# Group sums of three attention units on TensorE and ScalarE in place of VectorE, with half as many products of zeros

**Trace summary.** How to read it: one execution, slowest core, us unless ns; L and a number is a source line. 1 busy time by engine, 2 the same in 40 slices (tenths; PEclk the granted TensorE clock), 3 DMA queues, 4 the chain that set the end, 5 groups by cost and what they waited for, 6 DMA issues and landing times. The chain is left out here.

```text
span 747.9 us, 14948 instructions
## 1 busy us (share of the span) xinstructions
PE 725.4 (97%) x5724; PEld 689.0 (92%) x5724; DVE 576.8 (77%) x860; ACT 379.1 (51%) x868; POOL 315.5 (42%) x349
## 2 busy tenths in 40 slices
PE   8999999999999999999999999999999999999995
PEld 7898989878888889999999999998999998999995
DVE  6877788779676573666949999999777799767766
ACT  4675655645454423433555665654544564455341
POOL 3887133234433453341236466455322445242225
PEclk9999999999999999999999999999999999999999
DMA  8552536586765433212576967698876676867732
GB/s 282 192 201 89 166 94 198 178 269 193 210 206 170 127 106 110 85 58 85 170 292 235 400 236 296 254 383 297 341 265 249 226 279 247 319 222 279 276 110 84
DMA packets 81909, 158.50 MB, mean 212 GB/s; under 512 B 7824, under 2 KB 68240, under 8 KB 75696
## 3 DMA queue, kind: packets, MB, share of 16 engines
q1 hardware_dynamic: 81840, 157.57, 60.5%
HBM read 118.75 MB, written 38.80 MB: 211 GB/s over the span
## 5 line engine op out<-in xcount | busy, mean ns | idle before, releaser
L1394 PE MATMUL mlp_ps<-x_hi,wa_lo 128*128 128x288 f32 (+1 forms) x288 | 101.1, 351 | 3.5 <-DVE h_raw L2056 1.5
L1396 PE MATMUL mlp_ps<-x_hi,wa_hi 128*128 128x288 f32 (+1 forms) x288 | 97.2, 338 | 0.0
L1395 PE MATMUL mlp_ps<-x_lo,wa_hi 128*128 128x288 f32 (+1 forms) x288 | 97.2, 337 | 0.0
L2209 DVE TENSOR_TENSOR h_last_b<-wa_raw,h_last_a 128x384 fp32r<-128x384 f32 x72 | 74.7, 1054 | 1.3 <-ACT h_last_a L1869 0.7
L1582 PE MATMUL att_ps<-h_last_a,wa_hi 128*128 128x384 f32 x192 | 64.5, 336 | 3.0 <-DVE wa_raw L2221 2.4
L1584 PE MATMUL att_ps<-h_last_a,wa_hi 128*128 128x384 f32 x192 | 64.2, 334 | 0.0
L1583 PE MATMUL att_ps<-h_last_b,wa_hi 128*128 128x384 f32 x192 | 64.2, 334 | 0.0
L1394 PEld LDWEIGHTS mlp_ps<-x_hi,wa_lo 128*128 128x128 f32 x288 | 54.0, 188 | 10.0 <-DVE h_raw L2056 1.9
L1143 POOL TENSOR_TENSOR piece<-piece 128x128 f32<-128x128 f32 x64 | 36.5, 591 | 56.0 <-DMA piece<-in_w_out 54.7
L1869 ACT ACTIVATE h_last_a<-wa_raw 128x384 fp32r<-128x384 f32 x96 | 48.6, 520 | 21.0 <-POOL wa_raw L1166 10.5
L1396 PEld LDWEIGHTS mlp_ps<-x_hi,wa_hi 128*128 128x128 f32 x288 | 54.1, 188 | 4.3
(11 more groups left out here) (250 smaller groups left out, 2330.3 us busy)
## 6 DMA issues: line engine op xcount, KB each, us to landing
wa_hi<-w_scratch SPq DMA_DIRECT2D x24, 1792.0 KB, 9.1
u_even<-u_scratch SPq DMA_DIRECT2D x8, 1792.0 KB, 7.3
u_odd<-u_scratch SPq DMA_DIRECT2D x8, 1792.0 KB, 7.1
kq_in<-in_kq_whole SPq DMA_DIRECT2D x12, 608.0 KB, 5.3
w_scratch<-piece_hi SPq DMA_DIRECT2D x16, 448.0 KB, 3.7
w_scratch<-piece_lo SPq DMA_DIRECT2D x16, 448.0 KB, 4.5
u_scratch<-u_even SPq DMA_DIRECT2D x4, 1792.0 KB, 8.2
u_scratch<-u_odd SPq DMA_DIRECT2D x4, 1792.0 KB, 9.2
```

The costliest lines, as they stand in the source:

```text
L1394: nc.tensor.matmul(ps, wlo, xhi, start=(n == 0), stop=False)
L1395: nc.tensor.matmul(ps, whi, xlo, start=False, stop=False)
L1396: last = nc.tensor.matmul(ps, whi, xhi, start=False, stop=(n == len(pairs) - 1))
L2209: nc.vector.tensor_tensor(g_tile(1, quad, n), g_source(quad, n), g_tile(0, quad, n).bitcast(F32), ALU.subtract).then_inc(g_split, 1)
```

**Timings so far.**

| what | before |
|---|---|
| median of 3 runs | 751.11 us (750.88 to 754.6) |
| the profiled execution | 750.55 us |
| its span | 747.9 us |
| TensorE busy | 725.4 us (97%) |
| VectorE busy | 576.8 us (77%) |
| ScalarE busy | 379.1 us (51%) |
| TensorE busy from 0 to 26 us | 22.29 us |
| TensorE busy from 34 to 60 us | 26.00 us |
| granted clock of TensorE | 1.00 in every stretch of the first 60 us |

**Reference program.**

```python
B, H, S, D = q.shape
factor = 4
Sd = S // factor
q_d = q.reshape(B, H, Sd, factor, D).mean(axis=3)
k_d = k.reshape(B, H, Sd, factor, D).mean(axis=3)
v_d = v.reshape(B, H, Sd, factor, D).mean(axis=3)
out_d = sm_attn(q_d, k_d, v_d)
out_up = np.repeat(out_d, factor, axis=2)
# a local attention, |i - j| < factor, is added
x = (out_up + out_local)   # then max(x@w1, x@w2, x@w3) @ w_out, and leaky(x@w_in) @ w_out
```

**Change tried.** The group sums of units 1 to 3 (keys and the front of the queries, 231 groups of four) are no longer reductions on VectorE. TensorE adds the four members of each group by four products with the identity into a bank (`P`), and ScalarE copies the bank to where the sums were (`PC`). Unit 0 and all later sums stay on VectorE. Two blocks of products of zeros, 5 and 6 of them, go.

```diff
     put(0, ...
-        ("Z", 8), ("D", 0), ("D", 1), ("S", 0), ("H", 0), ("K", 0), ("Z", 5), ("E", 0), ("L", 0), ("D", 2), ("G", 0), ("S", 1), ("H", 1), ("K", 1), ("Z", 6), ("E", 1), ("L", 1),
-        ("LR", 2), ("G", 1), ("N", 0), ("NG", 0), ("S", 2), ("H", 2), ("K", 2), ("Z", 2), ("T", 0), ("Z", 3), ("E", 2), ("L", 2), ("D", 3), ("LR", 3), ("WL", 1),
-        ("V", 0), ("A", 0), ("W", 0, 0), ("W", 0, 1), ("LV", 2), ("XH", 0, 0), ("N", 1), ("NG", 1), ("XL", 0, 0), ("S", 3), ("H", 3), ("K", 3), ("Z", 2), ("G", 2), ("T", 1),
+        ("Z", 8), ("D", 0), ("S", 0), ("P", 1), ("H", 0), ("K", 0), ("E", 0), ("PC", 1), ("L", 0), ("G", 0), ("S", 1), ("P", 2), ("H", 1), ("K", 1), ("E", 1), ("PC", 2), ("L", 1),
+        ("LR", 2), ("G", 1), ("N", 0), ("NG", 0), ("S", 2), ("H", 2), ("K", 2), ("Z", 2), ("T", 0), ("Z", 3), ("E", 2), ("L", 2), ("LR", 3), ("WL", 1),
+        ("V", 0), ("P", 3), ("A", 0), ("W", 0, 0), ("W", 0, 1), ("LV", 2), ("XH", 0, 0), ("PC", 3), ("N", 1), ("NG", 1), ("XL", 0, 0), ("S", 3), ("H", 3), ("K", 3), ("Z", 2), ("G", 2), ("T", 1),
         ("Z", 3), ("E", 3), ("L", 3), ("G", 3), ("W", 1, 0), ("N", 2), ("NG", 2), ("V", 1), ("A", 1), ("Z", 8), ("LV", 3), ("WL", 2), ("T", 2), ("XH", 0, 1), ...
+Q_END = SD + sum(PART_GROUPS[FRONT][0])
+        def front_sums(u):
+            return mlp_ps[3][:, 256 * (u % 2):256 * (u % 2) + Q_END]
             def pooled_scores(u):
                 p, part = UNITS[u]
-                pe.wait_ge(sums_ready, u + 1)
+                if 1 <= u < PAIRS:
+                    pe.wait_ge(front_sums_ready, u)
+                else:
+                    pe.wait_ge(sums_ready, u + 1 if u == 0 else u + 2 - PAIRS)
+            def front_group_sums(u):
+                pe.wait_ge(kq_loaded[u % PAIRS], 16)
+                pe.wait_ge(pool_step, 3)
+                groups = kq_of(u)[:, 0:FACTOR * Q_END].rearrange("p (a f) -> p f a", f=FACTOR)
+                for f in range(FACTOR):
+                    last = nc.tensor.matmul(front_sums(u), ident[:, :], groups[:, f], start=(f == 0), stop=(f == FACTOR - 1))
+                last.then_inc(front_summed, 1)
+            def front_sums_copy(u):
+                act.wait_ge(front_summed, u)
+                nc.scalar.activation(kq_sum[:, u, 0:Q_END], front_sums(u), ACT.Copy).then_inc(front_sums_ready, 1)
```

More of the change, by code:

```diff
@@ L633, in build @@
         sums_ready = sem("sums_ready")
+        front_summed = sem("front_summed")
+        front_sums_ready = sem("front_sums_ready")
         masked = sem("masked")
@@ L1498, in _ @@
                     zeros(item[1])
+                elif item[0] == "P":
+                    front_group_sums(item[1])
                 elif item[0] == "T":
@@ L1814, in _ @@
                     local_exps(item[1])
+                elif item[0] == "PC":
+                    front_sums_copy(item[1])
                 elif item[0] == "NG":
@@ L1922, in group_sums @@
                     dve.wait_ge(att_done, JOB["sg1", p] + 1)
-                q_end = SD + sum(PART_GROUPS[FRONT][0])
-                lo, hi = {WHOLE: (0, KQ_SUM), FRONT: (0, q_end), BACK: (q_end, 2 * SD)}[part]
+                lo, hi = {WHOLE: (0, KQ_SUM), FRONT: (0, Q_END), BACK: (Q_END, 2 * SD)}[part]
                 src = kq_of(p)[:, FACTOR * lo:FACTOR * hi]
```

**Predicted.** A dependence chain through TensorE, VectorE and ScalarE bounds the first 26 us, TensorE the rest. The early 0.9 us is lost by unit 3; 1.1 us later, perhaps less 0.2, was summed as about +0.8: 751.9 us, range 750.0 to 753.2.

**Outcome.** Run time went up by 0.63%.

The change made the kernel slower by 0.63%: the ratio to the kernel before is 1.0063, 95% interval 1.0045 to 1.008. That is 4.7 us of 751, with 3.4 to 6.0 us by the interval. The ratio is not the quotient of the two medians, which are 4.4 us apart.

What follows compares the result with a forecast made beforehand.

Steps and rivals of the forecast that it cites:

- the price of an identity product: On TensorE, eight records of 231 columns per unit were estimated at 1.8 us, from twelve of 128 in about 1.6 us.
- VectorE's gain: On VectorE, without pair 1's reduction of about 1.1 us, unit 0's maxima were to come about 0.9 us earlier.
- The path through ScalarE: Unit 3's scores wait for ScalarE's copy behind two weight roundings and the x_hi rounding; unit 1's transposes start 1.1 us later.
- How a front delay reaches the end: After the front part, later work passes the 1.1 us delay on, perhaps less 0.2 us in later waits.

**Why the prediction was wrong.**

The forecast was 751.9 us, with a range of 750.0 to 753.2; 755.38 us was measured. The main cause of the outcome: the identity products that form the group sums read their streamed operand with a stride of 16 bytes, and each block of four products (eight records in the trace) took 3.51 us where 1.8 us had been forecast. Three such blocks lie on the dependence chain, and unit 2's transposes on TensorE started at 31.14 us in place of 25.20. With the same products on neighbouring columns (which leaves the right sums out) the block took 1.83 us, these transposes started at 26.11 us, and the kernel took 751.42 us against 750.92 us before (ratio 1.0005, 0.9987 to 1.0022), in place of 755.38 us against 751.0 us (ratio 1.0063, 1.0045 to 1.008). So for the block that it assumed the forecast of 0.8 us more holds within that interval (1.0 us less to 1.7 us more).

- **The step that failed: the price of an identity product.** It was taken from twelve records of 128 columns in 1.6 us, that is about 1.04 us for a thousand columns, or 1.9 us for eight records of 231; the forecast put 1.8. The scaling by columns was right (1.83 us measured for neighbouring ones), but those rows were of contiguous operands, and the change's operand takes every fourth element. The diff shows it: `rearrange("p (a f) -> p f a", f=FACTOR)`. Strides of 4, 8, 12 and 16 bytes gave 1.83, 1.91, 2.71 and 3.51 us. The Trainium skill, SBUF — State Buffer, section "Door 1: The DMA port swizzle (why `[64,N]` ≈ `[32,N]`)", says that SBUF has lines of 16 bytes and that full bandwidth needs two accesses or more to each line. By that rule 8 bytes are nearly free and 16 bytes are not, and the runs agree (1.91 and 3.51 us). The same note gives four float32 elements as the distance that one can stride for free; taken as a stride of 16 bytes that does not hold for this operand, and the measurement decides. I had not taken the note into the forecast.
- **VectorE's gain was real and of the size forecast.** With pair 1's sums off VectorE, unit 0's maxima were to come 0.9 us earlier; they started at 6.71 us in place of 7.53. The gain was lost in the first block: VectorE then waited 4.03 us for unit 1's scores.
- **The path through ScalarE gave the right time for cheap products, for the most part by luck.** The forecast was that unit 3's scores wait for the copy of its sums, which stands on ScalarE behind two weight roundings and the rounding of x, and that unit 1's and unit 2's transposes therefore start at 21.9 and, by the same 1.1 us, 26.3 us. With neighbouring columns they started at 21.73 and 26.11 us. But TensorE's own block for unit 3 ran from 17.17 to 19.00 us, so that the copy could not have come much earlier, and with the copy moved ahead of the second weight rounding the gain was only about 0.16 us: the block itself, which the forecast did not count for unit 3, was nearly as long a path. In the changed kernel the copy waited 1.41 us for TensorE, the roundings were long over, and the transposes started at 26.76 and 31.14 us.
- **How a front delay reaches the end.** The forecast took 0.2 us off a delay of 1.1 us for later waits (that leaves 0.9; its sum has 0.8). Pure delays of 1.3, 2.7, 4.0 and 5.6 us, made of zero products, cost 2.0, 2.6 (and 4.4 in another set of runs), 3.2 and 4.1 us, each known to about 1.5 us either way. The 5.9 us of the change cost 4.7 us (3.4 to 6.0). So most of a delay arrives, about 0.9 us of each microsecond by an estimate from the pure delays, and it is not shown that less than the whole arrives; this step of the forecast is not shown wrong. The delay alone explains the loss: the products on neighbouring columns, with 29 zero products in place of 8 ahead of unit 2's transposes (which then started at 31.51 us), gave a ratio of 1.0067 against 1.0063.
- **The zero products.** The forecast did not count their removal. Without the two blocks of 5 and 6 and without the rest of the change, the granted clock of TensorE was 0.52 from 9 to 19 us and the kernel took 752.69 us, ratio 1.002 (1.0004 to 1.0036). In the changed kernel TensorE was busy for 9.55 of these 10 us with the identity products in their place, and the clock stayed at 1.00. So this cost the change nothing, by luck as far as the forecast goes.

What stays open is how much of a front delay later waits take up, and which of them. In one pair of profiled executions TensorE's waits for the first layer's maxima and roundings shrank by 3.3 us with the change, but with a pure delay of 5.6 us the same waits had not shrunk, and they differ between executions of one kernel too. No version here beat the kernel before: the kernel before with pair 1's sums moved behind unit 0's maxima had unit 2's transposes 0.65 us earlier and a ratio of 1.0003 (0.999 to 1.0017).

**What to carry to other kernels.**

Before a reduction over neighbouring elements is moved to TensorE as a sum of products, look at the stride of the streamed operand, and take its price from a row with the same stride, not only the same number of columns; here a stride of 16 bytes between float32 elements cost 1.9 times the contiguous price (3.51 against 1.83 us). An operation taken off an engine in a dependence chain gains only its time on the chain, and what replaces it on the chain must not be longer than that: here 1.1 us of reduction became 3.5 us of products and 0.45 us of copy. It may also have hidden delays ahead of it: in the kernel before, first scores that came 0.7 us late changed nothing behind VectorE's reduction. Filler work may hold the clock, so its removal is to be tried by itself, and a stretch of zero products as a pure delay is a cheap way to learn what a microsecond at one place is worth at the end.

**What the hardware showed that I had not expected.**

- Four float32 products of 231 columns with 128 rows (eight records) cost 1.83, 1.91, 2.71 and 3.51 us at strides of 4, 8, 12 and 16 bytes. From 8 bytes on the time fits 0.31 us and 0.20 us a byte of stride, as if what counts were the bytes passed over. While the second block of the changed kernel ran (12.11 to 15.62 us) the DMA moved 320 GB/s, during the third (20.68 to 24.19 us) 87 GB/s, and both took 3.51 us: contention with transfers does not show.
- Without two blocks of zero products TensorE stood 2.61 us up to 9.34 us; the granted clock fell within this time (1.00 until 8.2 us, 0.50 from 8.4 us) and was 0.52 from 9 to 19 us. The four mask records took 1.65 us where they take 0.92 at the full clock.
- At the start of eight of the seventeen profiled executions the four mask records of unit 0 took longer too, up to 1.65 us, and with a granted clock of 1.00 from 5 to 8 us. No run here shows why.
